# Softmax of a local attention: the maximum as a bias of four exponentials, in place of a subtraction

**Trace summary.** One profiled execution on the slowest core, in us unless ns is written; L12 is line 12 of the kernel. 1 busy time (PEld: TensorE's weight loads), 2 busy tenths in 40 slices (PEclk: granted clock), 3 DMA queues, 4 the chain that ended last, 5 costly groups with the idle time before them and its releaser, 6 DMA issues.

```text
span 1135.2 us, 18731 instructions
## 1 busy us (share of the span) xinstructions
PE 1066.3 (94%) x7104; PEld 1035.5 (91%) x7104; DVE 855.6 (75%) x1307; ACT 539.9 (48%) x898; POOL 116.9 (10%) x134
## 2 busy tenths in 40 slices
PE   6779999999996899999999699999979899999998
PEld 5668989989996899999999699999969899999998
DVE  5789897697695995868678598575758985959593
ACT  2546665565574754444444354242435544444442
POOL 1122200000022500000002240000114200000000
PEclk9989999999998999999999999999989899999999
DMA  8426535535247425252523272424475443433401
GB/s 215 136 77 211 172 125 174 155 123 174 101 167 257 165 91 195 71 198 81 192 87 107 85 235 106 173 97 162 149 257 175 146 159 105 148 131 131 148 29 42
DMA packets 90633, 163.20 MB, mean 144 GB/s; under 512 B 8528, under 2 KB 74064, under 8 KB 90032
## 3 DMA queue, kind: packets, MB, share of 16 engines
q1 hardware_dynamic: 90544, 162.01, 43.1%
HBM read 99.06 MB, written 62.91 MB: 143 GB/s over the span
## 4 chain that ended last, share of the span: by engine, by line
PE 80%; DVE 9%; DMA 3%; issue 3%; ACT 2%; SPq 2%; POOL 1%; DVEq 0%; ACTq 0%; POOLq 0%
PE ps L613 41%; PE ps L552 32%; PE ps L489 3%; PE ps L512 3%; PE ps L501 2%; DMA w_raw<-in_w_down 2%; DVE o_lo L881 2%; SPq L351 1%; DVE s L918 1%; DVE g L925 1%; DMA first_qk<-in_qk_t 1%; DVE o_lo L887 1%; DVE w_lo L856 1%; DVE x L877 1%; DVE w_lo L851 1%
## 5 line engine op out<-in xcount | busy, mean ns | idle before, releaser
L552 PE MATMUL ps<-o_hi,w_hi 128*128 128x384 f32 x896 | 314.0, 350 | 41.7 <-ACT s L719 21.3
L552 PE MATMUL ps<-o_hi,w_lo 128*128 128x384 f32 x896 | 304.8, 340 | 0.0
L552 PE MATMUL ps<-o_lo,w_hi 128*128 128x384 f32 x896 | 304.3, 340 | 0.0
L613 PE MATMUL ps<-o_hi,w_hi 128*128 128x384 f32 x896 | 300.4, 335 | 0.0
L613 PE MATMUL ps<-o_lo,w_hi 128*128 128x384 f32 x896 | 300.4, 335 | 0.0
L613 PE MATMUL ps<-o_hi,w_lo 128*128 128x384 f32 x896 | 300.2, 335 | 0.0
L887 DVE TENSOR_TENSOR o_lo<-G,o_hi 128x768 fp32r<-128x768 f32 x224 | 214.7, 970 | 107.7 <-ACT o_hi L697 107.5
L697 ACT CAST o_hi<-G 128x768 fp32r<-128x768 f32 x224 | 187.4, 838 | 219.7 <-PE ps L613 198.4
L552 PEld LDWEIGHTS ps<-o_hi,w_hi 128*128 128x128 f32 x896 | 171.6, 192 | 51.2 <-ACT s L719 20.4
L552 PEld LDWEIGHTS ps<-o_lo,w_hi 128*128 128x128 f32 x896 | 172.1, 192 | 0.0
L552 PEld LDWEIGHTS ps<-o_hi,w_lo 128*128 128x128 f32 x896 | 171.7, 192 | 0.0
(11 more groups left out here) (61 smaller groups left out, 1032.0 us busy)
## 6 DMA issues: line engine op xcount, KB each, us to landing
g_dram<-g SPq DMA_DIRECT2D x256, 192.0 KB, 1.9
G<-g_dram SPq DMA_DIRECT2D x128, 384.0 KB, 4.9
qk<-in_qk_t SPq DMA_DIRECT2D x42, 330.0 KB
w_raw<-in_w_up SPq DMA_DIRECT2D x16, 512.0 KB, 4.3
w_raw<-in_w_down SPq DMA_DIRECT2D x16, 512.0 KB, 3.8
v_win<-in_v_w SPq DMA_DIRECT2D x42, 192.0 KB, 4.2
x<-d SPq DMA_DIRECT2D x16, 384.0 KB, 2.5
x<-x SPq DMA_DIRECT2D x4, 1536.0 KB, 7.7
```

The costliest lines, as they stand in the source:

```text
L552: last = nc.tensor.matmul(ps[:, u_bank(J, op), 0:TH], wt, ot, start=(n == 0 and op in (1, 2, 5)), stop=(n == 5), skip_group_check=True)
L613: last = nc.tensor.matmul(ps[:, banks.start + e, 0:TH], wt, ot, start=(fresh and c == 0 and i == 0), stop=(c == CH - 1 and i == 2), skip_g ...
```

**Old kernel.**

| what | value |
|---|---|
| three executions | 1136.48, 1138.83, 1140.78 us |
| span of the profiled execution | 1135.2 us |
| TensorE busy | 1066.3 us, 94% |
| VectorE busy | 855.6 us, 75% |
| ScalarE busy | 539.9 us, 48% |
| chain that ended last | TensorE 80%, VectorE 9%, ScalarE 2% |
| subtraction, line 831 | 48 times, 557 to 558 ns |
| maximum, line 829 | 48 times, 544 to 558 ns |
| exponential, line 634 | 511 to 530 ns each |
| first and last subtraction | 7.3 and 298.3 us |

**Computes.**

```python
# q, k, v: (4, 8, 768, 64); chunks of 32, left 16, right 8, 8 memory keys
scores = scale * np.matmul(q_c, k_full.transpose(0, 1, 3, 2))
scores = scores - np.max(scores, axis=-1, keepdims=True)
a = np.exp(scores)
a = a / (np.sum(a, axis=-1, keepdims=True) + 1e-09)
out[:, :, c_start:c_end] = np.matmul(a, v_full)
...
h = x @ w_in                       # x: (3072, 512), w_in: (512, 2048)
g = h * np.clip(h + 3.0, 0.0, 6.0) / 6.0
y = g @ w_out
...
h = y @ w_in2
g = np.maximum(0.01 * h, h)
return g @ w_out2
```

**Patch.** The subtraction on VectorE goes. VectorE multiplies the 128 x 4 maxima by minus the scale instead. ScalarE reads the scores from their bank, once per pair of heads (128 x 96), with that pair's scaled maximum as the bias per partition, and writes the probabilities to SBUF: four instructions in place of one. The score bank and the maxima are given free by the exponentials, where the subtraction gave the bank free before.

```diff
             def scores(n):
                 pe.wait_ge(qk_loaded[group_slot(n)], 16 * group_round(n))
                 if n >= 2:
-                    pe.wait_ge(centred, n - 1 if n < GPS else n)
+                    pe.wait_ge(exped, PAIRS * (n - 1 if n < GPS else n))
...
             def exponentiate(n):
-                act.wait_ge(centred, n + 1)
-                nc.scalar.activation(probs_of(n), probs_of(n), ACT.Exp, scale=SCALE).then_inc(exped, 1)
+                act.wait_ge(bias_ready, n + 1)
+                for p in range(PAIRS):
+                    nc.scalar.activation(probs_of(n)[:, p, :], ps[:, score_bank(n), p * KEYS:(p + 1) * KEYS], ACT.Exp,
+                                         bias=row_max[:, n % 2, p:p + 1], scale=SCALE).then_inc(exped, 1)
...
                 dve.wait_ge(scored, n + 1)
                 if n >= 2:
-                    dve.wait_ge(centred, n - 1)
+                    dve.wait_ge(exped, PAIRS * (n - 1))
                 nc.vector.reduce_max(row_max[:, n % 2], s, AX_X).then_inc(max_ready, 1)
                 dve.wait_ge(max_ready, n + 1)
-                nc.vector.tensor_tensor(probs_of(n), s, row_max[:, n % 2].unsqueeze(2).to_broadcast(per_key),
-                                        ALU.subtract).then_inc(centred, 1)
+                nc.vector.tensor_scalar_mul(row_max[:, n % 2], row_max[:, n % 2], -SCALE).then_inc(bias_ready, 1)
 
             def normalise(n):
                 s = probs_of(n)
-                dve.wait_ge(exped, n + 1)
+                dve.wait_ge(exped, PAIRS * (n + 1))
                 nc.vector.reduce_sum(row_sum[:], s, AX_X).then_inc(sum_ready, 1)
```

More of the change, by code:

```diff
@@ L164, in attention_mlp_mlp @@
         max_ready = sem("max_ready")
-        centred = sem("centred")
+        bias_ready = sem("bias_ready")
         exped = sem("exped")
```

**Effect.** About level: a run takes 0.4% more time than it did.

The changed kernel took 1142.29 us (median), against 1138.14 us for the kernel before: a ratio of 1.004, 95% interval 1.0026 to 1.0054. In a later comparison it took 1141.01 against 1139.14 us: 1.0013, interval 0.9999 to 1.0028, which by itself hardly tells a loss from none. So the change costs something like 0.13% to 0.4%, about 1.5 to 4.6 us; it does not save 1 us.

The account below looks back on a forecast made before the run. TensorE was taken to limit the 62 to 305 us stretch, with about 9 us of waits recoverable; 2 to 4 us gained, about half given back by ScalarE, made minus 1 us: 1138 us, range 1130 to 1150.

Parts of the forecast that it names:

- The opening groups hardly move: Groups before 62 us: should hardly move, their path running through loads, TensorE and VectorE work the change does not edit.
- The instructions' sizes: Per group: VectorE swaps 558 ns for about 198; ScalarE swaps 523 ns for four exponentials, 0.9 to 1.3 us together.
- The bank "should mostly be free in time": Among the first MLP's products: three attention passes and some three products between score sets mostly cover the bank's later release.
- The row of 2.5 us of waits: Profile, 62 to 305 us: scores waited 2.5 us for the subtraction, part of about 9 us a faster softmax could return.
- VectorE's relief is worth 2 to 4 us: 36 groups, 62 to 305 us: VectorE relieved by 0.36 us each, 13 us in all, returning 2 to 4 us.
- ScalarE's extra time gives half of the relief back, in later evictions: 36 groups: 0.4 to 0.8 us more ScalarE time each delays evictions and exponentials, returning about half the gain.
- The other side: scores wait for the fourth exponential, 36 times 0.5 us: Rival, 36 groups: each next scores wait 0.5 us for the bank, 18 us, 1157 us; slower by over 0.5%: chance 0.28.

**Why the prediction was wrong.**

The 36 groups among the products come in three blocks of twelve; a block's first and second scores are those of its first two groups, and a product is six matmuls, about 1.04 us. The main cause of the loss: the exponentials now hold the only score bank, and at the start of each block the second scores are due just one product after the first. They waited 2.10 us in the second and third block where they had waited 0.59 us. VectorE has the maximum of these second scores ahead of the first group's normalising, so the whole chain from the first scores to the first transposes grew from 7.66 us to 8.78 us in the second block and 9.73 us in the third; and behind the gap of 2.10 us the granted clock fell to 0.50 of full speed, 1.2 GHz. With the exponentials of the three first groups alone moved ahead in ScalarE's order the gap was 1.27 us, the chain 7.95 us, and the kernel took 1138.44 us, as fast as the kernel before beside it (1139.14) and faster than the changed kernel beside it (1141.01).

The prediction was a gain of 1 us: a relief of VectorE worth 2 to 4 us, of which ScalarE's extra time gives half back. The change lost about 1.5 to 4.6 us. That the time still lies between the 1130 and 1150 us that were given is owed to the width of that range and not to its sum. Step by step:

- *The opening groups hardly move.* Right: the two traces agree to 0.15 us through the first 62 us.

- *The instructions' sizes.* Right. The four exponentials took 1.02 us from start to end (estimated 0.9 to 1.3), where one had taken 0.52; the scaling took 196 ns (estimated 198). The Trainium skill, page "ScalarE: Activation LUTs", section "What ACT_TABLE_LOAD costs", gives an activation with a bias per partition about 280 ns and 0.833 ns per element, and an overlap of about 93 ns between neighbours: by it, as an estimate, 360 ns each and 1.16 us for four. The trace has 343 ns and 1.02 us, a little less.

- *The bank "should mostly be free in time", because some three products lie between two sets of scores.* This step failed. It is true of 33 of the 36 sets, which never waited. The table of slots puts the first two sets of a block one product apart, however, and there the kernel before waited already, 0.59 us for the subtraction. The row of 2.5 us of waits was read as a sum over 36 groups, when it stood for three waits, and those were the three places where the release of the bank is on the path.

- *VectorE's relief is worth 2 to 4 us.* This failed too. The relief, 0.36 us per group, was real, but VectorE spent it waiting: 2.50 us idle before the maximum of the second scores, in the second block. Its sum for the first group began 7.17 us after the first scores, against 6.05 us with the subtraction. And where no scores wait for the bank, no gain from the relief is seen: with the first scores of each block two products earlier, the two kernels took 1130.83 us (subtraction) and 1130.86 us (bias).

- *ScalarE's extra time gives half of the relief back, in later evictions.* It costs nothing by itself: with the subtraction kept and only the exponential cut in four, the kernel took 1138.57 us against 1138.25. What costs is that the bank is held until the fourth one ends. With the release alone moved behind the kernel's one exponential, and no extra work, it lost 0.18% (0.05 to 0.30): 1140.79 us against 1138.25.

- *The other side: scores wait for the fourth exponential, 36 times 0.5 us.* The mechanism was the right one, its count and its size were not: three waits in an execution, of 2.1 to 2.3 us in the first trace, of which part only moved from the transposes. From the second block's first scores to the last scores of all, that made 3.8 us in one trace of the changed kernel and 2.6 us in another (142.58 us before, 146.36 and 145.17 after), and not 18 us. In the first block it made 0.1 us up to the first transposes.

The sum of TensorE's waits hid the loss: 9.6 us before and 9.9 after. Behind the gap the products ran at half the clock and filled the time until the transposes were ready, so that wait vanished from the listing although the transposes came 1.1 us later. How much of the loss is the longer chain and how much the clock can be read for single blocks only. With the release alone moved, the same gap of 1.59 us came in the second and the third block: from first to third scores the one without a fall of the clock took 1.0 us more than before (10.79 and 9.79 us), the one with a fall 2.65 us more (12.44 us). In the changed kernel's second block the low clock was hidden behind the chain; in the third of the first trace it lasted longer, some 7 us in place of 3, and the chain took another microsecond (9.73 us). How often the longer stretch comes over all executions is not known, so the split of the median loss stays open.

**What to carry to other kernels.**

A resource that is released later costs at the place where its next user comes soonest, which here was the start of a block and not its steady part: read the count and the longest of the waits, not their sum, before spreading them over all groups. Ask too what stands behind the delayed instruction in each engine's own order, here a maximum ahead of the normalising of the group before. Before rewriting the arithmetic, look at the slots: moving the first scores of each block by two of them gained 0.67%, and after that no difference between the two forms of the softmax was measured (1130.83 and 1130.86 us).

**What the hardware showed.**

In these runs the granted clock went with the longest single gap and not with the sum of the idle time. In the second and third block's start, all four single gaps of 2.10 us (two traces of the changed kernel) were followed within 1.5 us by matmuls at 1.2 GHz. In the kernel before, pairs of gaps of 0.59 and 1.74 us, with scores and two products between them, were not, nor were pairs of 1.27 and 1.35 us with the exponentials moved ahead, though their sums are larger; with the bank's release alone moved behind the exponential, a gap of 1.6 us was followed by a fall in one case of two. The first block does not sort so cleanly: behind the changed kernel's gap of 2.30 us there the matmuls still stood 0.17 us apart, and the fall came behind the next gap, of 2.54 us.

Over its executions, without the one of 1509.84 us, the changed kernel's mean granted clock was 0.978, against 0.982 before. A difference of 0.004 of 1140 us at half speed is, as an estimate, some 9 us more at the lower level, worth at most 4.6 us of matmuls, and part of that is hidden behind other waits. The two traces of the changed kernel have some 10 and 7 us at 1.2 GHz in the two block starts, where the kernel before has none. The recorded clock is not complete, though: with the subtraction kept and the exponential cut in four, it says 1.00 from 60 to 82 us, while the matmuls of the products stand 0.32 us apart.

The Trainium skill, page "TensorE: Matmul & The Clock Gate", "Part 1: The HAM clock gate", says that this clock has two levels and follows TensorE's recent activity. The spacing of the matmuls here, 0.32 or 0.17 us, agrees with the two levels.
